# Attention stage of a fused attention and mixture kernel: output transposed on TensorE, decay work by pairs of chunks, chunk factors by transfers

## The chip, the cores and the metric

The kernel runs on one core of one Trainium2 chip. The metric is device time in microseconds (us), the median of several runs.

## The reference

Three layers follow one another, all in float32. The first is a gated linear attention with a complex decay, of 4 batches, 8 heads, 768 time steps and a head dimension of 48. The other two work on the 3072 resulting rows of 384 numbers.

```python
mag = np.sqrt(a_re * a_re + a_im * a_im)
scale = np.minimum(mag, 0.999) / (mag + 1e-06)
a_re_n, a_im_n = (a_re * scale, a_im * scale)
for t in range(S):
    new_re = ar * S_re - ai * S_im
    new_im = ar * S_im + ai * S_re
    kv = np.einsum('bhd,bhe->bhde', k[:, :, t], v[:, :, t])
    S_re, S_im = (new_re + kv, new_im)
    y[:, :, t] = np.einsum('bhd,bhde->bhe', q[:, :, t], S_re)
...
x = y.transpose(0, 2, 1, 3).reshape(B * S, H * D)
h = x @ w_in
x = (h * np.cos(h)) @ w_out
...
e_idx = np.argmax(x @ w_gate, axis=1)   # then one of 8 experts for each row
```

## The kernel before

The order of every engine's work is written out by hand, and semaphores tie the engines together. There are three stages: the attention, the layer with the cosine (8 groups of 384 rows), and the experts (31 slots). The change lies in the first, and in how its result reaches the second.

The attention works on 24 chunks of 128 time steps, 6 for each batch. The decays of a chunk are turned into logarithms and angles, summed along time by a matmul with a triangular matrix, and put back through Exp and Sin as factors on q and k. For each chunk, TensorE (PE) turns k and q in two halves of four heads (`turn`), makes k times v for the state (`outer`), the scores k times q of each head (`score`), and in the next step the output, from the masked scores `aT` and from the state (`output`). VectorE (DVE) copies kT, carries the state, makes the k side and masks the scores; ScalarE (ACT) copies qT and the output; GpSimd (POOL) makes the q side; SyncE (SP) issues the transfers.

The decay work of a whole batch (three pairs of chunks) is done one batch ahead, spread over the six steps of the batch before it by the functions `ahead`. In a log part ACT takes Ln and Exp, DVE inverts; `front_sums` on PE sums the logarithms of a chunk into bank 0, and `decays` on ACT makes the two Exps of it. Then ACT loads the table with the sine, `angle_of` takes Arctan, and for each chunk in turn `phase` (PE, one or two matmuls), `round_phase` (ACT) and `wrap` (DVE) follow one another through the same bank 0; `waves` makes cosine and sine for a pair. The decay across a chunk (`gdec`) comes from `half_sums`, `copy_half_sums`, `middle` and `middle_decays`, once for each batch. Before batch 0 this whole chain runs with nothing beside it.

The output of a chunk has time in its rows. ACT copies it (`copy_y`), PE turns it into columns by three transposes (`turn_rows`), and ACT copies those into `xrow` (`copy_x`), which holds all 24 chunks for the second stage.

```python
last = mm(bank[6][:, h * D:(h + 1) * D], aT[:, h, :], vs[:, n % RING, h * D:(h + 1) * D],
          start=True, stop=(c == 0))
if c > 0:
    last = mm(bank[6][:, h * D:(h + 1) * D], qT[:, n % 2, h, :], state[:, c % 3, h, :],
              start=False, stop=True)
```

Of the kernel before, what the change touches and what calls it, by code (L numbers as in the profile page):

```python
# [26 lines left out]
P = 128  # L27
# [5 lines left out]
LEAST_RE, MOST_RATIO2 = 0.7, 2.0  # L33
# [20 lines left out]
def build(nc, es, q, k, v, a_re, a_im, w_in, w_out, w_gate, w_og, w1, w2, out):  # L54
# [17 lines left out]
    PAIRS = C // 2  # L72
# [18 lines left out]
    least_re = place("least_re", [P, 1])  # L91
    most_ratio2 = place("most_ratio2", [P, 1])
# [9 lines left out]
    ranges = place("ranges", [P, 2, B * PAIRS])  # L102
# [13 lines left out]
    pick_half = place("pick_half", [P, 4 * C - 2])  # L116
    to_next = place("to_next", [2 * C, C])
    big0 = at[0]
    xrow = place("xrow", [P, NT, KC, P])

    batch0 = at[0]
    re = place("re", [P, C, M])
    im = place("im", [P, C, M])
    ld = place("ld", [P, C, M])
    gu = place("gu", [P, C, M])
    eqk = [place("eqk0", [P, 2, C, M]), None]
    W_IN, W_OUT = KC * DF * 4, FC * M * 4
    win_hi = place("win_hi", [P, KC, DF], F32R, offset=batch0)
    win_lo = place("win_lo", [P, KC, DF], F32R, offset=batch0 + W_IN)  # L130
    win_raw = place("win_raw", [P, KC, DF], offset=batch0 + W_IN)
    wout_lo = place("wout_lo", [P, FC, M], F32R, offset=batch0 + 2 * W_IN)
    wout_raw = place("wout_raw", [P, FC, M], offset=batch0 + 2 * W_IN)

    at[0] = trig0 = batch0 + 2 * W_IN + W_OUT
    cosp = place("cosp", [P, C, M])
    sinp = place("sinp", [P, C, M])
    eqk[1] = place("eqk1", [P, 2, C, M])
    wout_hi = place("wout_hi", [P, FC, M], F32R, offset=trig0)  # L140
    after_wout = trig0 + W_OUT
    side0 = at[0]
# [11 lines left out]
    y_row = place("y_row", [P, M])  # L154
    gdec = place("gdec", [2 * D, H, NT])
    state = place("state", [2 * D, 3, H, D])
    stmp = place("stmp", [2 * D, H, D])
    half_sum = place("half_sum", [2 * C, H, 2, D])
    ring0 = arena_end // 32 * 32 - 2 * RING * M * 4
    assert at[0] <= ring0, (at[0], ring0)  # L160
    qs = place("qs", [P, RING, M], offset=ring0)
    ks = place("ks", [P, RING, M], offset=ring0 + RING * M * 4)

    XM = G * M * 4
    xm_at = (ring0, after_wout)
    xm_hi = [place(f"xm_hi{n}", [P, G, KC, P], F32R, offset=xm_at[n]) for n in range(2)]
    xm_lo = [place(f"xm_lo{n}", [P, G, KC, P], F32R, offset=xm_at[n] + XM) for n in range(2)]
    assert after_wout + 2 * XM <= side0

# [8 lines left out]
    assert at[0] <= ring0, (at[0], ring0)  # L179
# [32 lines left out]
    assert at[0] <= ring0  # L212
# [42 lines left out]
    split_dram = nc.dram_tensor("expert_parts", [E, P, 2 * WN], F32, kind="Internal").ap()  # L255
    x2_dram = nc.dram_tensor("x2_rows", [NTOK, M], F32, kind="Internal").ap()
# [13 lines left out]
    re_in = [sem(f"re_in{p}") for p in range(PAIRS)]  # L270
    im_in = [sem(f"im_in{p}") for p in range(PAIRS)]
    re_log = sem("re_log")
    guess = sem("guess")
    guess_product = sem("guess_product")
# [28 lines left out]
    half_sums_done = sem("half_sums_done")  # L303
    half_sums_copied = sem("half_sums_copied")
    middle_sums = sem("middle_sums")
    more_consts = sem("more_consts")
    front = sem("front")
    exps = sem("exps")
# [16 lines left out]
    x_ps = sem("x_ps")  # L325
    x_copied = sem("x_copied")
# [58 lines left out]
    def steps():  # L385

        for n in range(-C, NT):
            b, c = n // C, n % C
            yield n, b, c

    def pair(t, p):

        return t[:, 2 * p:2 * p + 2, :]

    def weights_free(eng):

        eng.wait_ge(trig, NT // 2)
        eng.wait_ge(half_sums_done, B)
        eng.wait_ge(q_ready, LAST_B * C)
        eng.wait_ge(k_ready, LAST_B * C)  # L400
# [13 lines left out]
    def one(t, n):  # L414

        return t[:, bass.ds(n, 1), :].rearrange("p a m -> p (a m)")

# [41 lines left out]
    def _(sp):  # L459

        def load_pair(t, x, landed, b, p):
            for c in (2 * p, 2 * p + 1):
                sp.dma_start(shape3(t[:, c, :]), rows_of(x, b, c)).then_inc(landed[p], 16)
# [15 lines left out]

        for p in range(PAIRS):  # L480
            load_pair(re, a_re, re_in, 0, p)
            load_pair(im, a_im, im_in, 0, p)
        load_qk(0)
        load_qk(1)
        load_v(0)
        load_qk(2)
        load_v(1)
        for kk in range(KC):
# [5 lines left out]
        for n, b, c in steps():  # L494
# [5 lines left out]
            now, nxt = b + 1, b + 2  # L500
            if nxt < B:
                if c == 2:
                    for p in range(PAIRS):
                        sp.wait_ge(size_log, now * PAIRS + p + 1)
                        load_pair(re, a_re, re_in, nxt, p)
                if c >= 4:
                    p = c - 4
                    sp.wait_ge(phase_sum, now * C + 2 * p + 2)
                    load_pair(im, a_im, im_in, nxt, p)
            if c == 0 and 1 <= b + 1 < B:  # L510
                sp.wait_ge(phase_sum, (b + 1) * C)
                load_pair(im, a_im, im_in, b + 1, PAIRS - 1)
            if b == LAST_B:
                if c == 0:
                    weights_free(sp)
                if c < KC:
                    load_win(c)
                else:
                    load_wout(c - KC)
                    if c == C - 1:  # L520
                        load_wout(3)
            if n >= 0 and n + 2 < NT:
                if n >= 1:
                    sp.wait_ge(y_done, n)
                load_v(n + 2)

        sp.wait_ge(beyond_ready, 1)
        sp.wait_ge(x_copied, NT)

        def load_piece(b, n, g, i, t0):
            sp.wait_ge(fb_used, i + 1)
            for kk, p0, size, h, e0 in shares:
                for t, x in ((fa, a_re), (fi, a_im), (fq, q), (fk, k)):
# [6 lines left out]
                             allow_slow_non_contiguous=True).then_inc(fb_in, 16)  # L541
        with sp.If(sp.value_load(beyond[0:1, 0:1], min_val=0, max_val=1)):
            pieces(sp, load_piece)

# [46 lines left out]
        def store_rows(g):  # L591
            sp.wait_ge(x2_copied, G * (g + 1))
            sp.dma_start(x2_dram[bass.ds(g * GT, GT), :].rearrange("(t p) m -> p t m", p=P),
                         x2[:, :, :]).then_inc(x2_stored, 16)
        load_piece_of(0, 0)
# [3 lines left out]
        with sp.Fori(1, NG - 1) as g:  # L599
            split_expert(g)  # L600
            store_rows(g)
# [16 lines left out]
    def _(pool):  # L618
# [5 lines left out]
        nc.gpsimd.memset(least_re[:, :], LEAST_RE)  # L624
        nc.gpsimd.memset(most_ratio2[:, :], -MOST_RATIO2)
# [14 lines left out]
        nc.gpsimd.memset(pick_half[:, :], 0.0).then_inc(more_consts, 1)  # L640
        nc.gpsimd.memset(to_next[:, :], 1.0).then_inc(more_consts, 1)
        pool.wait_ge(consts, 10)
        pool.wait_ge(more_consts, 2)
        nc.gpsimd.tensor_copy(pick_half[:, 2 * C - 2:2 * C], halves[:, :]).then_inc(more_consts, 1)
# [79 lines left out]
    def _(act):  # L724
# [61 lines left out]
        def ahead(b, c, place_in_step):  # L786

            if b + 1 == B:
                return
# [1017 lines left out]
```

## Time and profile before

| what | us |
|---|---|
| three runs | 1213.18, 1220.23, 1222.19 |
| median | 1220.23 |
| profiled execution, device time | 1229.8 |
| its span, first to last instruction | 1228.0 |
| PE busy | 1092.3 (89%) |
| DVE busy | 736.1 (60%) |
| ACT busy | 576.8 (47%) |
| POOL busy | 359.7 (29%) |

The busy shares are averages over three stages with different limits: the attention ends near 414 us, the second stage near 930 us. PE's busy time counts a matmul for as long as it is under way, also when the weight load sets the pace. The granted clock of PE is given as a share of its full speed, 2.4 GHz; it has two levels, 1.0 and 0.5, and a mean over a stretch says how much of it was at the lower one.

### The profile page before, as it was taken

What the parts mean: (1) busy time and instruction counts of PE and PEld (TensorE: products, weight loads), DVE (VectorE), ACT (ScalarE), POOL (GpSimd) and SP (SyncE); (2) the same over time, 40 slices, a digit from 0 to 9 for tenths busy, and PEclk for the clock granted to TensorE, in tenths of its full rate; (3) what the DMA queues carried; (4) which work ended last, traced back from release to release, by engine and by line L of the source; (5) the groups of instructions that cost most, each with busy time, mean ns of one, the idle gap of its engine ahead of it and who ended that gap; (6) DMA issues with size and microseconds to landing.
All of it is one profiled execution on the core that took longest, in us unless ns stands there. A gap on an engine that the chain in (4) does not pass through costs nothing.

```text
span 1228.0 us, 20539 instructions
## 1 busy us (share of the span) xinstructions
PE 1092.3 (89%) x6327; PEld 998.1 (81%) x6328; DVE 736.1 (60%) x1254; ACT 576.8 (47%) x1114; POOL 359.7 (29%) x354
## 2 busy tenths in 40 slices
PE   0688998987999889999999999999559999999996
PEld 0277686787799879999999899999458999999996
DVE  4174465467458598989898899989442222222221
ACT  6464464366433556566557565666202222222221
POOL 0132221123222162635353443536001222222220
PEclk9966985898989899999999999999659999999999
DMA  9123324142245073646455463747477776883110
GB/s 167 26 49 75 65 53 78 33 84 39 40 109 169 18 239 120 227 149 231 139 189 188 140 216 111 250 145 231 134 235 243 253 247 195 259 259 122 38 40 2
DMA packets 190739, 172.13 MB, mean 140 GB/s; under 512 B 133359, under 2 KB 138514, under 8 KB 190288
## 3 DMA queue, kind: packets, MB, share of 16 engines
q1 hardware_dynamic: 186704, 160.49, 44.2%
q0 software_dynamic: 3968, 10.82, 2.8%
q8 instruction: 33, 0.54, 0.2%
q14 instruction: 34, 0.28, 0.1%
HBM read 111.50 MB, written 61.15 MB: 141 GB/s over the span
## 4 chain that ended last, share of the span: by engine, by line
PE 61%; DVE 20%; issue 8%; ACT 6%; DMA 4%; SPq 1%; DVEq 0%; POOL 0%; ACTq 0%; POOLq 0%
PE bank L1770 11%; PE bank L1740 10%; PE bank L1644 9%; PE bank L1633 8%; PE bank L1570 3%; DVE kr L1385 3%; DVE g_lo L1401 3%; DMA wexp<-expert_parts 3%; PE bank L1587 3%; DVE rr L1388 3%; DVE rr L1397 2%; PE bank L1474 2%; PE bank L1584 2%; PE bank L1748 2%; PE bank L1559 1%
## 5 line engine op out<-in xcount | busy, mean ns | idle before, releaser
L1644 PE MATMUL bank<-wout_hi,g_lo 128*128 128x384 f32 x384 | 132.5, 345 | 18.0 <-DVE g_lo L1401 17.5
L681 POOL TENSOR_TENSOR ew_lo<-ew_raw,ew_hi 128x512 fp32r<-128x512 f32 x96 | 139.8, 1456 | 14.8 <-issue 7.0
L679 POOL CAST ew_hi<-ew_raw 128x512 fp32r<-128x512 f32 x96 | 66.8, 696 | 243.4 <-DMA ew_raw<-in_moe_w 243.2
L1633 PE MATMUL bank<-xm_hi,win_lo 128*128 128x384 f32 x384 | 134.5, 350 | 0.0
L1633 PE MATMUL bank<-xm_lo,win_hi 128*128 128x384 f32 x384 | 130.5, 340 | 0.0
L1633 PE MATMUL bank<-xm_hi,win_hi 128*128 128x384 f32 x384 | 130.3, 339 | 0.0
L1644 PE MATMUL bank<-wout_hi,g_hi 128*128 128x384 f32 x384 | 129.9, 338 | 0.0
L1644 PE MATMUL bank<-wout_lo,g_hi 128*128 128x384 f32 x384 | 129.5, 337 | 0.0
L1770 PE MATMUL bank<-wexp,hT_hi 128*128 x496 | 127.5, 338 | 0.0
L994 ACT CAST hT_hi<-bank 128x512 fp32r<-128x512 f32 x62 | 33.4, 590 | 186.1 <-PE bank L1748 186.1
L1740 PE MATMUL bank<-wexp,sT_hi 128*128 x372 | 118.2, 399 | 0.0
L660 POOL TENSOR_TENSOR qe<-qs,eqk 128x384 f32<-128x384 f32 x24 | 24.2, 1009 | 295.9 <-PE bank L1549 172.3
L1391 DVE SCALAR_TENSOR_TENSOR rr<-kr,rr 128x384 f32<-128x384 f32 x128 | 97.5, 762 | 4.4
L1570 PE MATMUL bank<-qT,kT 96*128 96x128 f32 x384 | 97.5, 344 | 2.4 <-ACT qT L842 2.3
L710 POOL DMA_INDIRECT out_rows<-ys,idx_out x31 | 31.5, 1017 | 228.9 <-DVE idx_in L1428 119.4
L1401 DVE TENSOR_TENSOR g_lo<-rr,g_hi 128x384 fp32r<-128x384 f32 x128 | 96.2, 752 | 1.8 <-ACT g_hi L931 1.8
L1644 PEld LDWEIGHTS bank<-wout_hi,g_lo 128*128 128x128 f32 x384 | 72.4, 188 | 26.5 <-DVE g_lo L1401 26.3
L924 ACT ACTIVATE rr<-rr 128x384 f32<-128x384 f32 x128 | 67.4, 526 | 49.8 <-DVE rr L1391 46.5
L1770 PEld LDWEIGHTS bank<-wexp,hT_hi 128*128 128x128 f32 x496 | 90.4, 188 | 0.0
L1770 PE MATMUL bank<-wexp,hT_lo 128*128 x248 | 86.4, 349 | 1.4 <-DVE hT_lo L1441 1.2
L1397 DVE TENSOR_TENSOR rr<-rr,bank 128x384 f32<-128x384 f32 x128 | 70.0, 547 | 23.8 <-ACT rr L926 23.1
L1441 DVE TENSOR_TENSOR hT_lo<-bank,hT_hi 128x512 fp32r<-128x512 f32 x62 | 40.0, 686 | 72.8 <-ACT hT_hi L994 72.8
(205 smaller groups left out, 2570.1 us busy)
## 6 DMA issues: line engine op xcount, KB each, us to landing
wexp<-expert_parts SPq DMA_DIRECT2D x96, 512.0 KB, 4.7
ew_raw<-in_moe_w SPq DMA_DIRECT2D x96, 256.0 KB, 3.1
expert_parts<-ew_hi SPq DMA_DIRECT2D x96, 256.0 KB, 2.1
expert_parts<-ew_lo SPq DMA_DIRECT2D x96, 256.0 KB, 2.5
re<-in_a_re SPq DMA_DIRECT2D x24, 192.0 KB, 3.9
im<-in_a_im SPq DMA_DIRECT2D x24, 192.0 KB, 3.8
qs<-in_q SPq DMA_DIRECT2D x24, 192.0 KB, 3.6
ks<-in_k SPq DMA_DIRECT2D x24, 192.0 KB, 3.9
```

The lines of the kernel that those rows point to most:

```text
L679: nc.gpsimd.tensor_copy(ew_hi[:, i % PB, :], ew_raw[:, i % PB, :]).then_inc(piece_hi, 1)
L681: nc.gpsimd.tensor_tensor(ew_lo[:, i % PB, :], ew_raw[:, i % PB, :], ew_hi.bitcast(F32)[:, i % PB, :], ALU.subtract).then_inc(piece_split, 1)
L924: nc.scalar.activation(r, r, ACT.Abs).then_inc(red_abs, 1)
L1391: nc.vector.scalar_tensor_tensor(out=r, in0=k_now, scalar=-TURN_LO, in1=r, op0=ALU.mult, op1=ALU.add).then_inc(red2, 1)
L1397: nc.vector.tensor_tensor(r, r, bank[f % HB][:, 0:GT], ALU.mult).then_inc(g_full, 1)
L1401: nc.vector.tensor_tensor(g_lo[:, f % 2, :], rr[:, f % HB, :], g_hi.bitcast(F32)[:, f % 2, :], ALU.subtract).then_inc(g_ready, 1)
L1441: nc.vector.tensor_tensor(hT_lo[:, hf * 4:hf * 4 + 4, :].rearrange("p f t -> p (f t)"), bank[5 + hf][:, :], hT_hi.bitcast(F32)[:, hf * 4:h ...
L1570: last = mm(bank[3 + hf][:, at_h * P:(at_h + 1) * P], kT[:, h, :], qT[:, n % 2, h, :], start=True, stop=True)
L1633: last = mm(bank[f % HB][:, 0:GT], w[:, kk, f * P:(f + 1) * P], x[par][:, :, kk, :], start=(m == 0), stop=(m == len(parts) - 1))
L1644: last = mm(bank[4 + t][:, 0:M], a[:, f % 2, t * P:(t + 1) * P], w[:, f, :], start=(f == 0 and m == 0), stop=(f == FC - 1 and m == 2))
L1740: last = mm(bank[1 + hf][:, :], x[:, kk, :], weights(at_e, part, kk * F2 + hf * 512, 512), start=(kk == 0 and m == 0), stop=(kk == KC - 1 ...
L1770: last = mm(bank[3 + par][:, 0:M], x[:, f, :], weights(at_e, part, W1N + f * M, M), start=(f == 0 and m == 0), stop=(f == FC2 - 1 and m == 2))
```

## The change

Three parts of the attention are written anew.

- The output is made transposed: v and the state are the weights (48 columns), the masked scores and qT are streamed (128 columns). Even heads write rows 0 to 47 of bank 6 and odd heads rows 64 to 111, so a pair of heads stands side by side in the array's columns. `turn_rows` and `copy_x` go. ACT copies the bank (`copy_y`), SP stores it into a DRAM tensor of columns (`store_rows_of`), and the second stage loads its groups from there (`load_group`), the splits being by 128 columns of x instead of by chunk.
- The decay work is pipelined by pairs of chunks (d, called a duo below), in every pair of steps: an odd step has the log part of some duos (`log_step`), an even one the sines (`wave_step`). Each pair of steps loads both ACT tables. Sums alternate between banks 0 and 7. The first step of the pipeline is 7 ahead of chunk 0.
- The factors across a chunk come by transfers: the last row of one Exp, the first row of the other and the first row of the log decay are stored into DRAM (`decay_rows`, three transfers a duo) and read back as columns (`decay_columns`, six transfers a duo, each of 768 single elements); ACT takes an Exp of one of them (`first_decays`) and DVE two small products (`between_chunks`).

The two checks on the input's range move from ACT to DVE, as reductions over 768 elements.

```diff
-            last = mm(bank[6][:, h * D:(h + 1) * D], aT[:, h, :], vs[:, n % RING, h * D:(h + 1) * D],
-                      start=True, stop=(c == 0))
-            if c > 0:
-                last = mm(bank[6][:, h * D:(h + 1) * D], qT[:, n % 2, h, :], state[:, c % 3, h, :],
-                          start=False, stop=True)
...
+            for i in range(HH):
+                if i % 2 == 0:
+                    pe.wait_ge(masked, 2 * n + i // 2 + 1)
+                for h in (2 * i, 2 * i + 1):
+                    rows = slice(h % 2 * P // 2, h % 2 * P // 2 + D)
+                    last = mm(bank[6][rows, i * P:(i + 1) * P], vs[:, n % RING, h * D:(h + 1) * D], aT[:, h, :],
+                              start=True, stop=(c == 0))
                 if c > 0:
+                    for h in (2 * i, 2 * i + 1):
+                        rows = slice(h % 2 * P // 2, h % 2 * P // 2 + D)
+                        last = mm(bank[6][rows, i * P:(i + 1) * P], state[:, c % 3, h, :], qT[:, n % 2, h, :],
+                                  start=False, stop=True)
...
-            for kk in range(KC):
-                last = nc.tensor.transpose(bank[7][:, kk * P:(kk + 1) * P], y_row[:, kk * P:(kk + 1) * P],
-                                           ident[:, :])
...
+        def decay_rows(d):
+
+            sp.wait_ge(exps, 2 * d + 2)
+            for part, row in enumerate((eqk[P - 1:P, d % DEC, :, 0, :], eqk[0:1, d % DEC, :, 1, :],
+                                        ld[0:1, d % AHEAD, :, :])):
+                sp.dma_start(rows_dram[d:d + 1, part, :, :], row).then_inc(rows_out, 16)
+
+        def decay_columns(d):
+
+            sp.wait_ge(rows_out, 48 * (d + 1))
+            for part, t in enumerate((end_q, mid_k, first_d)):
+                for s in range(2):
+                    sp.dma_start(t[s * D:(s + 1) * D, 2 * d:2 * d + 2, :],
+                                 rows_dram[d, part, :, :].rearrange("c (h d) -> d c h", h=H),
+                                 allow_slow_non_contiguous=True).then_inc(rows_back, 16)
...
+        def log_step(n):
+
+            d = (n + 3) // 2
             if n >= 0:
                 copy_q(n, 0)
...
+            elif d - 1 < ND:
+                logs_now()
+            if 0 <= d - 1 < ND:
+                first_decays(d - 1)
+            if 0 <= d < ND:
+                shrink_of(d)
             if n >= 0:
                 copy_q(n, 1)
+            if 0 <= d + 2 < ND:
+                guess_inverse(d + 2)
+            if 0 <= d + 1 < ND:
+                size_of(d + 1)
+            if 0 <= d < ND:
+                decays(2 * d)
+                decays(2 * d + 1)
             if n >= 1:
                 copy_y(n - 1)
+            if 0 <= d < ND:
+                waves_now()
+                angle_of(d)
...
+        for n in steps():
             if n >= 0:
                 turn(n, 0)
+            ahead(n, 0)
+            if n >= 0:
+                if n % C < C - 1:
                     outer(n)
                 turn(n, 1)
+            if n >= 1:
+                output(n - 1)
+            ahead(n, 2)
+            if n >= 0:
+                for h in range(H):
                     score(n, h)
+            ahead(n, 3)
```

On PE, a step of the kernel before in which logarithms are summed, from its second half turn on; the last three rows alternate with the sum until all eight heads are done (`aT` are the masked scores, `vs` v, `ld` the log decays):

```order
L1542 MATMUL bank<-ident,kf 96x128 x4
L1549 MATMUL bank<-ident,qf 96x128 x4
L1474 MATMUL bank<-ld,from_mid 128x384
L1584 MATMUL bank<-vs,aT 128x48
L1587 MATMUL bank<-state,qT 128x48
L1570 MATMUL bank<-qT,kT 128x128
```

In the kernel after, from the sum in an odd step over the first half turn of the even step to the even step's first phase matmuls, its outer product and its output:

```order
L1489 MATMUL bank0<-ld_81,from_mid_68 128x384
L1553 MATMUL bank3<-qT_90,kT_91 128x128 x4
L1553 MATMUL bank4<-qT_90,kT_91 128x128 x4
L1489 MATMUL bank7<-ld_81,from_mid_68 128x384
L1525 MATMUL bank1<-ident_49,kf_88 96x128 x4
L1532 MATMUL bank2<-ident_49,qf_87 96x128 x4
L1498 MATMUL bank0<-im_74,upto_turns_66 128x384
L1500 MATMUL bank0<-gu_82,carry_last_67 128x384
L1542 MATMUL bank5<-vs_89,kf_88 96x48 x8
```

Outputs and scores are apart now, and the phase matmuls stand ahead of the outer product and the second half turn. On ACT, in the step of a batch where the tables change, before:

```order
L758 ACTIVATE eqk1_87<-bank0 128x384 [waits front]
L759 ACTIVATE eqk1_87<-bank0 128x384
L819 ACT_TABLE_LOAD
L768 ACTIVATE im_76<-im_76 128x768 x3
L848 COPY y_row_97<-bank6 128x384 [waits x_ps,y_done]
L773 ACTIVATE gu_78<-bank0 128x384 [waits phase_sum]
L842 COPY qT_94<-bank2 96x512 [waits y_done,qT_ps]
L852 COPY xrow_74<-bank7 128x384 [waits x_ps]
```

And after, in an odd step, behind its copy of qT and its first table load:

```order
L804 ACTIVATE first_d_96<-first_d_96 96x16 [waits rows_back]
L787 ACTIVATE gu_82<-ld_81,log_tiny_52 128x768 [waits log_mag]
L827 COPY qT_90<-bank2 96x512 [waits y_done,qT_ps]
L773 ACTIVATE ld_81<-re_73 128x768 [waits trig,rows_out,re_in3]
L775 ACTIVATE gu_82<-ld_81 128x768 [waits re_log]
L783 ACTIVATE gu_82<-gu_82,unit_51 128x768 [waits ratio_square]
L797 ACTIVATE eqk_79<-bank0 128x384 [waits k_ready,rows_out,q_ready,front]
L798 ACTIVATE eqk_79<-bank0 128x384
L797 ACTIVATE eqk_79<-bank7 128x384 [waits k_ready,rows_out,q_ready,front]
L798 ACTIVATE eqk_79<-bank7 128x384
L834 COPY yT_93<-bank6 128x512 [waits x_stored0,y_done]
L853 ACT_TABLE_LOAD
```

A wait for the transfers (`rows_back`) now stands at the head of every odd step on ACT, and the second table load and the Arctan behind it come after the Exps of both chunks.

## Rows read from the trace of the kernel before

**Rows 1.** Windows by stage; busy time of each engine, PE's granted clock, DMA share

```profile
64.00:164.00 100.00, 88.32 (x528) 75.56 (x528) 55.23 (x78) 53.71 (x88) 22.34 (x18) 0.76 0.34 65
164.00:262.00 98.00, 87.46 (x532) 75.14 (x532) 53.03 (x75) 49.73 (x84) 21.83 (x19) 0.77 0.32 61
262.00:348.00 86.00, 74.56 (x525) 64.24 (x525) 52.07 (x75) 49.52 (x84) 21.80 (x18) 0.90 0.24 46
348.00:414.00 66.00, 61.41 (x489) 60.15 (x488) 43.37 (x62) 20.73 (x35) 13.73 (x13) 0.86 0.40 120
```

**Rows 2.** Timeline of PE: first turn, last chunk's turn, first matmul of stage two

```profile
64.12 1.02 PE L1542 MATMUL bank<-ident,kf 128*96 128x128 f32 x4 [0.31 <-DVE kf L1242]
...
398.68 0.60 PE L1542 MATMUL bank<-ident,kf 128*96 128x128 f32 x4
...
413.82 0.67 PE L1633 MATMUL bank<-xm_hi,win_lo 128*128 128x384 f32 x1
```

**Rows 3.** Timeline of ACT: its first work on the first loaded pair

```profile
4.70 0.94 ACT L731 ACTIVATE gu<-re,least_re 128x768 f32<-128x768 f32 x1 [0.72 <-DMA re<-in_a_re]
```

**Rows 4.** Groups of PE in time: passes at the full clock, then at the lower

```profile
241.27 0.81 PE L1499 MATMUL bank<-im,upto_turns 128*128 128x384 f32 x2
...
379.96 1.48 PE L1559 MATMUL bank<-vs,kf 128*96 128x48 f32 x16
382.48 0.61 PE L1542 MATMUL bank<-ident,kf 128*96 128x128 f32 x4 [1.04 <-DVE kT L1248]
...
383.37 0.32 PE L1584 MATMUL bank<-vs,aT 128*128 128x48 f32 x2
...
384.04 0.32 PE L1584 MATMUL bank<-vs,aT 128*128 128x48 f32 x2
...
169.95 0.50 PE L1584 MATMUL bank<-vs,aT 128*128 128x48 f32 x2
...
171.23 0.50 PE L1584 MATMUL bank<-vs,aT 128*128 128x48 f32 x2
```

**Rows 5.** Groups of DVE, 164 to 262 us: busy time, mean ns, idle before

```profile
L1248 DVE COPY kT<-bank 96x512 f32<-96x512 f32 x13 | 8.9, 683 | 15.3 <-PE bank L1542 15.3
...
L1238 DVE TENSOR_TENSOR ke<-ks,eqk 128x384 f32<-128x384 f32 x6 | 6.1, 1013 | 0.0
L1241 DVE TENSOR_TENSOR kf<-ke,cosp 128x384 f32<-128x384 f32 x6 | 4.7, 788 | 0.2
L1267 DVE TENSOR_TENSOR state<-stmp,gdec 96x384 f32<-96x384 f32 x4 | 4.0, 997 | 0.1
L1174 DVE SCALAR_TENSOR_TENSOR gu<-gu,bank 128x384 f32<-128x384 f32 x6 | 3.3, 555 | 12.4 <-ACT gu L773 12.4
L1242 DVE TENSOR_TENSOR kf<-ke,sinp 128x384 f32<-128x384 f32 x6 | 3.3, 549 | 0.0
...
L1161 DVE SCALAR_TENSOR_TENSOR ld<-ld,gu 128x768 f32<-128x768 f32 x3 | 2.8, 946 | 0.0
```

**Rows 6.** Groups of ACT, the same stretch

```profile
L842 ACT COPY qT<-bank 96x512 f32<-96x512 f32 x12 | 6.9, 576 | 10.8 <-PE bank L1549 10.8
L758 ACT ACTIVATE eqk<-bank 128x384 f32<-128x384 f32 x6 | 3.0, 492 | 8.5 <-PE bank L1474 8.4
...
L768 ACT ACTIVATE im<-im 128x768 f32<-128x768 f32 x3 | 2.3, 835 | 0.0
L819 ACT ACT_TABLE_LOAD x1 | 1.3, 1283 | 0.0
```

**Rows 7.** DMA queue of the same stretch (packets, MB, share of 16 engines); a small load

```profile
q1 hardware_dynamic: 31360, 5.93, 31.5%
...
wg<-in_moe_w_gate SPq DMA_DIRECT2D x3, 4.0 KB, 1.9
```

**Rows 8.** Timeline of PE: a wait and what ended it

```profile
186.42 0.64 PE L1542 MATMUL bank<-ident,kf 128*96 128x128 f32 x4 [2.58 <-DVE kf L1242]
...
187.66 2.55 PE L1559 MATMUL bank<-vs,kf 128*96 128x48 f32 x16
```

More of the change, by code:

```diff
@@ L385, in steps, with duo, of_chunk @@
     def steps():
[L387 to L400, printed above, removed]
+        for n in range(1 - 2 * AHEAD, NT):
+            yield n
+    def duo(t, d, ring):
+        return t[:, d % ring, :, :]
+    def of_chunk(t, n, ring):
+        return t[:, n // 2 % ring, n % 2, :]
     def pieces(eng, emit, begin=None):
@@ L498, in _ @@
                 load_qk(n + RING)
[L500 to L521, printed above, removed]
+            if n % 2 == 0 and 0 <= (n + 2) // 2 < ND:
+                decay_columns((n + 2) // 2)
+            d = (n + 9) // 2
+            if n % 2 == 1 and AHEAD <= d < ND:
+                sp.wait_ge(phase_sum, 2 * (d - AHEAD) + 2)
+                sp.wait_ge(ratio_most, d - AHEAD + 1)
+                load_duo(re, a_re, re_in, d)
+                load_duo(im, a_im, im_in, d)
+            if 14 <= n < 14 + KC:
+                load_win(n - 14)
+            if n == 21:
+                sp.wait_ge(phase_sum, NT)
+                for part in range(4):
+                    load_wout(part)
+            if n == 22:
+                sp.wait_ge(x_stored[0], 64)
+                sp.wait_ge(x_stored[1], 32)
+                load_group(0, 0)
             if n >= 0 and n + 2 < NT:
@@ L896, in _ @@
+        for n in steps():
+            if n % 2 == 1:
+                log_step(n)
+            else:
+                wave_step(n)
+            if 20 < n:
+                high_win(n - 21, 0)
+                high_win(n - 21, 1)
+        act.wait_ge(q_ready, NT)
+        act.wait_ge(k_ready, NT)
+        high_wout(0)
+        act.wait_ge(x_in[0], 16)
+        for kk in range(KC):
+            high_rows(0, kk)
         copy_y(NT - 1)
-        copy_x(NT - 1)
         def piece_size(b, n, g, i, t0):
@@ L938, in chunk, with group @@
                 turns(n + 2, f + 2)
-        def group(g, par, first=False, last=False):
+        def group(g, par, x_landed, first=False, last=False):
             for i in range(FC):
@@ L1604, in _ @@
+            last.then_inc(y_done, 1)
+        for n in steps():
             if n >= 0:
                 turn(n, 0)
-                if n >= 2:
-                    turn_rows(n - 2)
-                if c < C - 1:
+            ahead(n, 0)
+            if n >= 0:
+                if n % C < C - 1:
                     outer(n)
                 turn(n, 1)
-            ahead(b, c, 0)
-            for h in range(H):
-                if n >= 1:
-                    output(n - 1, h)
-                if n >= 0:
-                    score(n, h)
-                if h % 2 == 1:
-                    ahead(b, c, 1 + h // 2)
```

719 lines of the change are left out of this document (317 added, 402 removed).

## Prediction, made before the changed kernel was run

> **What bounds the kernel now.** I began with the windows by stage, since the change lies in the attention alone. Before the first chunk stand 64.1 us in which only decay work runs (first turn, [rows 2]). Then 18 chunks with decay work beside them take 100, 98 and 86 us a batch, 15.8 us a chunk; the last batch, which has none, takes 66 with its tail, 11 a chunk [rows 1]. Stage two begins at 413.8 [rows 2]. In the batches with decay work PE is busy for 88% of the time, but its clock is granted at 0.76, 0.77 and 0.90: so 38% of this time, (1 - 0.81) / 0.5, goes at the lower level. The timelines of PE, DVE and ACT show why: each waits in turn for another, and after such a wait the array is slow. A wait of 2.58 us for k [rows 8] is followed by sixteen passes that take 2.55, where 1.48 is the price at the full clock [rows 4]. No engine is at its limit: DVE is busy for 53 us of 98, ACT for 50 [rows 1]. What counts is the chain that goes round among the engines, and the clock along it.
>
> **Prices.** A head's six passes start 0.67 apart at the full clock, 112 ns a pass, and 1.28 at the lower, 213 ns [rows 4]. Streams of 48 and 128 columns average the same there, so the weights of 128 columns set the pace. A matmul of 384 columns takes 0.65 (0.81 less a tail of 0.16 by which a burst's end lies behind its last issue), an outer product 1.32 (1.48 less the tail), a half turn of k and q 0.89 (382.48 to 383.37) [rows 4]. At the lower clock each doubles. ACT and DVE are in [rows 5, 6].
>
> **The part before chunk 0.** It now needs two duos' logs instead of three pairs' and waits for fewer sums. Step by step from the first landed data at 4.7 [rows 3]: Ln and Exp of 0.83 each, inverse and ratio on DVE (three of 0.95), square: 10. The next duo lands near 10.5 (estimate: six loads more are issued ahead of it), and in the written order its Ln, Exp and inverse come before the first duo's size: 17.4 after the first's log sum. Two more of 0.95 bring the logs to 19.3, a sum at the lower clock to 21, the Exps to 23, table (1.28) and Arctan to 25, two phases with rounding and wrap to 31, cosine and sine to 34. Then square, table, the tiny Exp, the next duo's shrink and log: 38.4; its two sums at the lower clock delay the first turn to 41.5. Against 64.1 this is 22.6 us less.
>
> **A pair of steps.** From the end of an odd step's first half turn, at the full clock:
> (a) to the sums: copy of qT 0.58, table 1.28, Exp of 16 elements 0.2 (between 0 and the 0.49 of 384), two products of 16 (each between 0 and 0.55; 0.15 taken), copy of kT 0.68, the state's add 0.55 and product 1.00, log decay 0.95: 5.5. Beside it PE does outer product, half turn and output, 1.32 + 0.89 + 1.79 = 4.0, which is hidden.
> (b) sum, eight scores (16 passes), sum: 0.65 + 1.79 + 0.65 = 3.1.
> (c) two Exps 0.98, copy of the output 0.58, table 1.28, Arctan 0.83: 3.7. PE has only a half turn to do here and idles for some 3 us.
> (d) the even step, in PE's order: phase 1.3, outer product 1.32, half turn 0.89, output 1.79, phase 1.3: 6.6; then rounding 0.49, wrap 0.56, k side 1.01 + 0.79 + 0.55 = 2.35, half turn 0.89: together 10.9.
> With five tails of 0.16 the sum is D = 24 us. DVE's own work, now 53 us for six chunks, 17.7 a pair [rows 1], and 19.6 with two new reductions at 0.95 each (as the other passes over 768 elements), lies beside it, and so do the removed `turn_rows` and half sums; the second table load is on the chain, as counted. At the lower clock (b) gains 3.1, (d) 7.5, and (a) 2.5, since PE's 8.0 then stick out over 5.5: 13 more, D = 37. With the 38% of [rows 1], D = 24 + 13 x 0.38 = 28.9: 14.5 a chunk, hardly less than the 15.8 of now.
>
> The output's price is the open one. Serial, 32 passes by the row are 3.58 a chunk, as now, since each streams 128 columns; if the two heads of a pair run side by side it is 1.79. No row shows two matmuls at once. I take the half: the pairs share neither weights, columns nor output rows, and [rows 1] show weight loads busy beside matmuls for most of the time, so that the array does two things at once already.
>
> **The sum.** Steps 0 to 20 have decay work: 10.5 pairs. Steps 21 and 22 take 10 each as the last batch's now (348 to 398.7 for five, [rows 1, 2]), and step 23 with its tail 12: now 15.1 [rows 2], less 3 for two shorter outputs. The attention then ends at 41.5 + 10.5 x 28.9 + 32 = 377 instead of 413.8: 37 us less. The profiled execution would go from 1229.8 to 1193. It stands 9.6 above the median, so I take the saving off the median: 1220 - 37 = 1183. Stage two costs nothing new: splits of the same size; its loads of 576 KB land while a group of some 60 us runs, and if one were late it would be a wait of a few us a group. D decides: the gain is nil at D = 32.4.
>
> **Rivals.**
> *Serial output.* Then D is 26 at the full clock and 44 at the lower, and PE, which has more to do, idles less; with a third at the lower clock D = 32, the end comes at 413 and the time stays near 1219 (1193 to 1250 for a share of 0.2 to 0.5). For it: no row of now has two matmuls at once. What the Trainium skill, TensorEngine Tiling (Array Packing), section Tiling Modes, says bears on this: tiles of the array load and multiply in parallel, but a change of tiling mode drains the engine. By it the half holds, less two drains a chunk; nothing in this trace shows either.
> *Transfers late, slower than before.* Six transfers a duo bring 4608 single elements, 288 for each of 16 DMA engines. The rows they read leave near 12.5 in the pair of steps and land 2 later (a small load takes 1.9, [rows 7]); after stores and loads queued ahead on SP they go out near 18. ACT waits for them at the head of the next odd step, at D + 2 = 31; behind this wait are queued its shrink, the other copy of qT and the Exps, so DVE's log, PE's sums and scores wait too. With 2 us of latency 11 us are left: 38 ns an element. Now 192 bytes take 0.315 x 98 us x 16 / 31360 = 15.8 ns [rows 1, 7], and 4 bytes should not take more. The gain is gone at 50 ns, and from 54 ns on it is slower by over 1%; 80 ns would give D = 41 and 1310 us. The Trainium skill, DMA: Bandwidth & Descriptors, Rules for kernel authors, advises against it: a last dimension that isn't contiguous becomes one descriptor an element. The packets of 192 bytes agree that the count decides, 16 ns for 0.2 KB; the single element no row shows.
> *The clock.* The idle 3 us in (c), and a shorter one behind the k side, come in every pair of steps. Now a wait of 2.58 was enough to lose the clock [rows 8]. If over half of the time is at the lower level, D = 30.5 and more, 1200 to 1240; a share of 0.74 would make it slower by 1%. Against it: outputs and scores in long runs of 128 columns leave no weights to wait for. If less than a fifth, D is under 26.6 and the time under 1159.
>
> **Chances.** Forecast, halves with a share of 0.2 to 0.5 (1159 to 1200): 0.42. Faster than that: 0.08. Serial output: 0.27, spread about 1219. Transfers late: 0.10. Clock over half low: 0.13. About 1%, 12 us, is what a measurement tells here. Faster by more: 0.42 + 0.08, a quarter of the serial case (0.07) and a third of the clock's (0.04): 0.61. Slower: transfers 0.10, a third of serial 0.09, a third of the clock's 0.04: 0.23. Within: 0.16. The range leaves out the best case (0.08) below 1158 and above 1245 the transfers and the worst serial and clock cases (0.12).
>
> **What would show it.** PE's first turn near 41.5; pairs of steps of about 29 us; the four output passes of a pair of heads in 0.22 us or so instead of 0.45 (v alone); PE waiting for Arctan some 3 us in each even step; ACT's table load followed by the tiny Exp without a wait; stage two as long as now. I am wrong if ACT waits there for DMA, if output passes start 112 ns apart, or if the clock of the attention is under 0.7.

## The result, and the profile after

| | before | after |
|---|---|---|
| median, us | 1221.21 (4 runs, 1213.18 to 1225.82) | 1155.72 (4 runs, 1148.69 to 1159.6) |
| ratio to before, 95% interval | | 0.9464 [0.9395, 0.9532] |
| profiled execution, us | 1229.8 | 1154.77 |

The kernel is 65 us faster by the medians, where 37 were forecast; 1155.72 lies 2 us below the range of 1158 to 1245, with single runs on either side of its edge. The two profiled executions are 75 us apart, since that of before lay 8.6 above its median. The windows of after by stage (busy time of each engine, granted clock, DMA share), cut at the first turn, at the last step but two, at the first matmul of stage two and at the routing:

```profile
0.00:40.17 40.17, 10.29 (x14) 4.04 (x15) 22.71 (x29) 24.24 (x33) 8.75 (x22) 1.00 0.77 138
40.17:307.78 267.61, 201.02 (x1659) 167.16 (x1659) 192.58 (x286) 160.62 (x244) 72.77 (x61) 0.93 0.55 96
307.78:343.81 36.03, 24.01 (x257) 21.68 (x257) 27.51 (x43) 16.88 (x25) 6.61 (x7) 0.91 0.39 128
343.81:804.37 460.56, 436.79 (x2521) 426.99 (x2521) 410.24 (x676) 287.52 (x610) 204.47 (x196) 0.98 0.55 186
804.37:1152.90 348.53, 315.35 (x1695) 283.90 (x1695) 100.95 (x266) 79.71 (x157) 63.58 (x62) 0.94 0.54 173
```

The first turn comes 24.0 us earlier than in [rows 2]; from there to stage two it takes 303.6 us instead of 349.7, 46.1 less; stage two takes 460.6 instead of 467.1, stage three 348.5 instead of 347.1. That is the 75. Ahead of the first turn the clock's 1.00 says little: the first two sums ran at the lower clock's price, four passes in 2.90 us where [rows 4] have two in 0.81.

```profile
18.57 2.90 PE L1489 MATMUL bank<-ld,from_mid 128*128 128x384 f32 x4 [18.57 <-DVE ld L1189]
```

Against [rows 1] two columns moved in a way that a simple reading wouldn't expect: PE is busy for 75% of the attention's main part instead of 88%, and yet its clock is granted at 0.93 instead of 0.76, 0.77 and 0.90.

One pair of steps at the full clock, on PE's timeline (start, duration, in brackets the idle time ahead and what ended it):

```profile
270.49 0.60 PE L1525 MATMUL bank<-ident,kf 128*96 128x128 f32 x4
...
274.24 0.91 PE L1498 MATMUL bank<-im,upto_turns 128*128 128x384 f32 x2 [2.72 <-ACT im L808]
...
275.64 1.48 PE L1542 MATMUL bank<-vs,kf 128*96 128x48 f32 x16
...
277.93 0.42 PE L1569 MATMUL bank<-aT,vs 128*48 128x128 f32 x4
278.18 0.39 PE L1574 MATMUL bank<-qT,state 96*48 96x128 f32 x4
278.40 0.39 PE L1569 MATMUL bank<-aT,vs 128*48 128x128 f32 x4
...
284.08 0.64 PE L1525 MATMUL bank<-ident,kf 128*96 128x128 f32 x4 [0.91 <-DVE kf L1228]
...
291.00 0.91 PE L1489 MATMUL bank<-ld,from_mid 128*128 128x384 f32 x2 [2.11 <-DVE ld L1189]
...
294.18 0.60 PE L1525 MATMUL bank<-ident,kf 128*96 128x128 f32 x4
```

Four passes of a head pair start 0.22 us after the last four (278.18, 278.40), where two took 0.22 before [rows 4]: the two heads run side by side. PE waits 2.72 us for Arctan. The pair takes 23.69 us, and the passes behind the wait of 2.72 are at the full clock (outer product 1.48); in [rows 8] the same outer product took 2.55 behind a wait of 2.58. This pair and the one ahead of it, by windows:

```profile
246.40:270.49 24.09, 18.13 (x156) 14.99 (x155) 18.07 (x27) 14.32 (x22) 6.97 (x6) 0.93 0.55 111
270.49:294.18 23.69, 17.59 (x157) 14.57 (x156) 15.59 (x25) 12.86 (x20) 7.54 (x6) 1.00 0.43 69
```

The one ahead has a short stretch at the lower clock at its start, where a batch begins (its first phase is one matmul, L1495), and leaves it within five us:

```profile
250.16 0.91 PE L1495 MATMUL bank<-im,upto_turns 128*128 128x384 f32 x2 [2.72 <-ACT im L808]
...
252.43 1.05 PE L1525 MATMUL bank<-ident,kf 128*96 128x128 f32 x4
...
255.15 0.52 PE L1569 MATMUL bank<-aT,vs 128*48 128x128 f32 x4
255.50 0.39 PE L1574 MATMUL bank<-qT,state 96*48 96x128 f32 x4
```

ACT does not wait for the transfers, here or at any other of the twelve duos: its tiny Exp follows the table load at once.

```profile
211.25 1.28 ACT L850 ACT_TABLE_LOAD   x1
212.54 0.22 ACT L804 ACTIVATE first_d<-first_d 96x16 f32<-96x16 f32 x1
```

At the end of the attention stage two waits for DVE's splits of the weights and of the first rows, 5.5 us behind the last output:

```profile
336.99 2.35 DVE L1260 TENSOR_TENSOR win_lo<-win_raw,win_hi 128x1024 fp32r<-128x1024 f32 x2
...
339.26 1.75 DVE L1266 TENSOR_TENSOR wout_lo<-wout_raw,wout_hi 128x1536 fp32r<-128x1536 f32 x1
...
340.93 1.49 DVE L1271 TENSOR_TENSOR xm_lo<-xm_raw,xm_hi 128x384 fp32r<-128x384 f32 x3
...
343.81 0.69 PE L1604 MATMUL bank<-xm_hi,win_lo 128*128 128x384 f32 x1 [5.51 <-DVE range L1398]
```

So the pair at the full clock is as forecast, and the share of the time at the lower clock is not. The experiments ask what holds it.

### The profile page after: what moved, and what is told of

Its sections match the earlier page's. It is cut to its first block, busy times and chain, and to the rows that moved or that the text cites. A ratio compares the mean times of both kernels' runs of the same rounds, so it can differ in the third digit from the quotient of the medians.

```text
span 1152.9 us, 20296 instructions
## 1 busy us (share of the span) xinstructions
PE 987.5 (86%) x6143; PEld 903.8 (78%) x6144; DVE 754.0 (65%) x1297; ACT 569.0 (49%) x1066; POOL 356.2 (31%) x347
## 4 chain that ended last, share of the span: by engine, by line
PE 65%; DVE 15%; ACT 10%; issue 6%; DMA 4%; DVEq 0%; POOL 0%; SPq 0%; ACTq 0%; POOLq 0%
PE bank L1615 12%; PE bank L1604 12%; PE bank L1741 11%; PE bank L1711 11%; DMA wexp<-expert_parts 3%; PE bank L1553 2%; PE bank L1719 2%; DVE kr L1404 2%; DVE g_lo L1420 2%; PE bank L1489 2%; DVE rr L1407 2%; DVE rr L1416 2%; PE bank L1542 2%; PE bank L1498 2%; ACT L850 1%
## 5 line engine op out<-in xcount | busy, mean ns | idle before, releaser
L722 POOL TENSOR_TENSOR ew_lo<-ew_raw,ew_hi 128x512 fp32r<-128x512 f32 x96 | 136.1, 1418 | 14.9 <-issue 7.1
L1410 DVE SCALAR_TENSOR_TENSOR rr<-kr,rr 128x384 f32<-128x384 f32 x128 | 101.2, 791 | 4.4
L701 POOL TENSOR_TENSOR qe<-qs,eqk 128x384 f32<-128x384 f32 x24 | 26.7, 1112 | 225.0 <-PE bank L1532 192.7
L1420 DVE TENSOR_TENSOR g_lo<-rr,g_hi 128x384 fp32r<-128x384 f32 x128 | 88.6, 692 | 1.8 <-ACT g_hi L949 1.8
L1404 DVE TENSOR_SCALAR kr<-kr 128x384 f32<-128x384 f32 x128 | 80.3, 627 | 5.8 <-ACT kr L936 5.7
L936 ACT ACTIVATE kr<-bank 128x384 f32<-128x384 f32 x128 | 62.4, 488 | 41.6 <-PE bank L1604 41.5
```

Source lines behind the costliest of these rows:

```text
L722: nc.gpsimd.tensor_tensor(ew_lo[:, i % PB, :], ew_raw[:, i % PB, :], ew_hi.bitcast(F32)[:, i % PB, :], ALU.subtract).then_inc(piece_split, 1)
L936: nc.scalar.activation(kr[:, f % 2, :], bank[f % HB][:, 0:GT], ACT.Copy, scale=1.0 / TURN, bias=MAGIC).then_inc(k_round, 1)
L1404: nc.vector.tensor_scalar(k_now, k_now, MAGIC, None, ALU.subtract).then_inc(k_int, 1)
L1410: nc.vector.scalar_tensor_tensor(out=r, in0=k_now, scalar=-TURN_LO, in1=r, op0=ALU.mult, op1=ALU.add).then_inc(red2, 1)
L1420: nc.vector.tensor_tensor(g_lo[:, f % 2, :], rr[:, f % HB, :], g_hi.bitcast(F32)[:, f % 2, :], ALU.subtract).then_inc(g_ready, 1)
```

## Experiments

Two theories of the clock. A: it hangs on what the output makes the array do, in each pass; before, 128 columns were loaded and 48 streamed, now 48 are loaded and 128 streamed, two heads at once. B: it hangs on the waits of the chain, as I had read [rows 8], and pipelining by pairs made them harmless.

**The output alone, in the kernel before.** Pairs of heads stand where heads stood, between the scores; all else is as before.

```diff
-            last = mm(bank[6][:, h * D:(h + 1) * D], aT[:, h, :], vs[:, n % RING, h * D:(h + 1) * D],
+            for h in (2 * i, 2 * i + 1):
+                rows = slice(h % 2 * P // 2, h % 2 * P // 2 + D)
+                last = mm(bank[6][rows, i * P:(i + 1) * P], vs[:, n % RING, h * D:(h + 1) * D], aT[:, h, :],
...
-                if n >= 1:
-                    output(n - 1, h)
+                if n >= 1 and h % 2 == 0:
+                    output(n - 1, h // 2)
```

> The kernel before with one part of the change alone: the output is made transposed, two heads of a pair side by side, in the place where it stood; the row transposes and copies behind it stay as they were, and so work on a tile of another layout (the result is not the reference's). Theory A, what the array streams sets its clock: 32 passes that load 128 columns and stream 48 become 32 that stream 128, two at once; the granted clock from the first turn to the end of the third batch rises from 0.81 to 0.90 or more, a chunk takes about 12.2 us instead of 15.8 (13.1 at the full clock, less 1.8 for the output, times 1.08), the time is near 1155. Theory B, the waits of the chain set the clock: it stays at 0.78 to 0.84, a chunk takes 13.7 at least, the time is near 1182. If the output is hidden behind other engines, both lose 30 us of this: 1190 and 1220, and the clock still tells them apart.

Measured: 1188.22 us (1178.07 to 1196.01), 0.9787 [0.9709, 0.9866] of before. From the first turn to stage two:

```profile
63.45:368.94 305.49, 265.53 (x2066) 198.21 (x2066) 202.43 (x286) 174.26 (x293) 79.24 (x67) 0.92 0.37 80
```

Its clock is 0.92 (0.82 in the same stretch of before), and 0.90 where decay work runs, with the old order of the chain. That is theory A; the time fits the case in which the output is hidden behind other engines, for which 1190 was expected. The profile is of the fastest of its four runs, 1178.07, so its clock stands at the upper end.

**Serial halves, in the kernel after.**

```diff
-            for i in range(HH):
...
-                for h in (2 * i, 2 * i + 1):
...
+            for at_i, h in enumerate((0, 2, 4, 6, 1, 3, 5, 7)):
...
+                i, rows = h // 2, slice(h % 2 * P // 2, h % 2 * P // 2 + D)
```

> The kernel after with the even heads' outputs first and the odd heads' behind them, so that no two matmuls that stand next to one another lie in different halves of the array's columns. If side by side is what makes it half price, the 32 passes take 3.6 us instead of 1.8. Hidden in odd steps, on the path in even ones: a pair of steps takes 27.2 instead of 25.4, the time is near 1175; 1195 if both steps pay. Theory A (what streams sets the clock): the clock stays at 0.9 or more, since all passes still stream 128 columns. If the order makes no difference, the time is the changed kernel's within 5 us and the halves overlap for another reason.

Measured: 1185.97 us (1183.37 to 1191.83), 0.9752 [0.9689, 0.9815] of before and 30 above the changed kernel.

```profile
255.72 0.38 PE L1571 MATMUL bank<-qT,state 96*48 96x128 f32 x2
255.94 0.42 PE L1568 MATMUL bank<-aT,vs 128*48 128x128 f32 x4
256.16 0.43 PE L1571 MATMUL bank<-qT,state 96*48 96x128 f32 x4
256.43 0.38 PE L1568 MATMUL bank<-aT,vs 128*48 128x128 f32 x2
```

Two passes take 0.22 us now. Only at the seam, where the last even head and the first odd one are neighbours, do four share 0.22 (255.94 and 256.16). So the order of issue makes the half price, and it was worth 30 us. Where these go shows in one pair of steps at the full clock, its even and its odd step, first of the changed kernel and then of this one:

```profile
146.67:160.26 13.59, 9.96 (x89) 8.06 (x87) 8.52 (x15) 7.61 (x12) 0.00 (x0) 1.00 0.52 74
160.26:171.36 11.10, 8.53 (x85) 7.40 (x86) 9.84 (x15) 8.29 (x13) 7.26 (x6) 1.00 0.65 126
```

```profile
149.81:164.75 14.94, 11.31 (x89) 9.41 (x87) 9.75 (x16) 7.61 (x12) 0.00 (x0) 1.00 0.48 68
164.75:175.83 11.08, 9.88 (x84) 8.76 (x85) 9.82 (x15) 8.28 (x13) 7.24 (x6) 1.00 0.64 125
```

The even step alone pays, 1.35 us, and the odd one hides it, as the first case had it. Over 10.5 pairs that is some 14 us; beside the rest of the 30 stands the clock, 0.90 here (first window of the next experiment) and 0.93 there.

**The old operands, in the kernel after.**

```diff
-                    last = mm(bank[6][rows, i * P:(i + 1) * P], vs[:, n % RING, h * D:(h + 1) * D], aT[:, h, :],
-                              start=True, stop=(c == 0))
...
+                last = mm(bank[6][:, h * D:(h + 1) * D], aT[:, h, :], vs[:, n % RING, h * D:(h + 1) * D],
+                          start=True, stop=(c == 0))
```

and the same for the state and qT.

> The kernel after with the output's operands as in the kernel before: masked scores and qT are loaded as weights of 128 columns, v and the state are streamed, 48 columns; the copy and the stores behind it work on a tile of another layout (the result is not the reference's). The 32 passes take 3.6 us by the row, as in the serial experiment, but stream 48 columns instead of 128. Theory A: the clock of the attention falls to about 0.8, a pair of steps takes 26 + 18 x 0.38 = 33 us, the time is near 1235. Theory B (the waits set the clock, and pipelining by pairs removed the bad ones): the clock and the time are those of the serial experiment, 1175 to 1195.

Measured: 1204.68 us (1202.22 to 1207.98), 0.9895 [0.9838, 0.9951] of before. It has as many passes as the serial kernel, at the same pace (two in 0.22 us at the full clock), in the same place, with the same wait for Arctan, and takes 19 us more. The attention of the serial kernel, and of this one:

```profile
40.28:376.31 336.03, 269.00 (x1914) 227.72 (x1914) 221.33 (x328) 177.81 (x268) 80.98 (x68) 0.90 0.48 90
```

```profile
39.96:395.38 355.42, 294.09 (x1914) 260.39 (x1915) 220.52 (x328) 177.82 (x268) 79.29 (x68) 0.83 0.45 85
```

The clock is 0.90 in the one and 0.83 in the other. They part most at the beginning of a batch. PE's timeline there in the serial kernel, which comes back to the full clock with the first output passes:

```profile
265.70 1.65 PE L1495 MATMUL bank<-im,upto_turns 128*128 128x384 f32 x2 [2.72 <-ACT im L808]
...
271.92 0.52 PE L1571 MATMUL bank<-qT,state 96*48 96x128 f32 x2
272.27 0.38 PE L1568 MATMUL bank<-aT,vs 128*48 128x128 f32 x2
```

And with the old operands, which stays at the lower one through all of its output (0.63 where 0.39 is the full price) and the phase behind it; such a stretch is PE without a wait, 17.00 us busy of 17.00 at a clock of 0.50:

```profile
278.84 1.65 PE L1495 MATMUL bank<-im,upto_turns 128*128 128x384 f32 x2 [2.68 <-ACT im L808]
...
290.74 0.63 PE L1570 MATMUL bank<-state,qT 96*128 96x48 f32 x2
291.17 1.61 PE L1498 MATMUL bank<-im,upto_turns 128*128 128x384 f32 x2
```

```profile
101.20:118.20 17.00, 17.00 (x72) 15.05 (x73) 4.43 (x8) 3.20 (x6) 0.00 (x0) 0.50 0.41 58
```

Theory B falls: it wanted the same clock in both. Theory A has the sign, but 1235 was too much: the clock is 0.83 and not 0.8, and the time 30 below.

**Fill of the wait for Arctan**, in the kernel after (`FILL` is 11):

```diff
+                        pe.wait_ge(exps, 2 * d + 1)
+                        for _ in range(FILL if n >= 2 else 0):
+                            mm(bank[0][:, M:M + P], ident[:, :], ident[:, :], start=True, stop=True)
                         phase(2 * d)
```

> The kernel after with eleven more matmuls of 128 by 128 (22 passes, some 2.4 us, into unused columns of bank 0, read by nobody) in PE's wait for Arctan in each even step. They do no work of the kernel. If idle time of the array is the second thing that takes its clock, beside what it streams, the granted clock from the first turn to step 21 rises from 0.93 to 0.98 or more, a pair of steps takes 24 us instead of 25.4, and the time is 12 to 15 us below the changed kernel's: near 1142. If the lower stretches come from something else (the thin steps at a batch's edges), clock and time stay, 1152 to 1160. If the matmuls are not hidden, it is slower by up to 10 x 2.4 us.

Measured: 1147.57 us (1142.56 to 1150.17), 0.9415 [0.9337, 0.9493] of before, an interval that overlaps the changed kernel's: 8 us by the medians, unclear. From the first turn to stage two its profile is 3.2 us shorter than the changed kernel's (303.64, the second and third window at the start):

```profile
40.40:340.84 300.44, 247.37 (x2134) 211.28 (x2134) 220.45 (x328) 177.49 (x268) 79.37 (x68) 0.95 0.53 101
```

PE's timeline behind a batch's first output:

```profile
210.72 1.64 PE L1490 MATMUL bank<-ld,from_mid 128*128 128x384 f32 x2 [3.08 <-DVE ld L1190]
```

The clock rises from 0.93 to 0.95 and not to 0.98: with the wait for Arctan filled, no lower stretch stands behind it any more, and six of the seven waits of 2.1 to 3.1 us for the log decay have one beside them (3.08 us here, behind an output without the state), where in the changed kernel four of the seven had. Waits count, then, but for little as long as the output is of the new form.

**Columns twice**, in the kernel after: six more transfers of single elements a duo.

```diff
                 for s in range(2):
+                    sp.dma_start(again[s * D:(s + 1) * D, part, 2 * d:2 * d + 2, :],
+                                 rows_dram[d, part, :, :].rearrange("c (h d) -> d c h", h=H),
+                                 allow_slow_non_contiguous=True).then_inc(rows_back, 16)
                     sp.dma_start(t[s * D:(s + 1) * D, 2 * d:2 * d + 2, :],
...
-            act.wait_ge(rows_back, 96 * (d + 1))
+            act.wait_ge(rows_back, 192 * (d + 1))
```

> The kernel after with each of the six column transfers of a duo issued twice, the second into an unused tile, and ACT waiting for all twelve: 9216 single elements a duo instead of 4608. My rival said that slow transfers would stall ACT at the head of an odd step. If the transfers have room, ACT's tiny Exp still follows the table load at once, or waits under 2 us, and the time is within 1% of the changed kernel's: 1150 to 1167. If an element cost 38 ns or more, or SP's issues (some 0.55 us each, six more) push the last columns behind ACT's need, a pair takes 2 to 4 us more: 1176 to 1196.

Measured: 1162.49 us (1160.93 to 1165.35), 0.9559 [0.9482, 0.9636] of before, 7 above the changed kernel. ACT waits once, before chunk 0, and for none of the eleven duos behind:

```profile
36.72 0.21 ACT L808 ACTIVATE first_d<-first_d 96x16 f32<-96x16 f32 x1 [1.79 <-DMA first_d<-decay_rows]
```

The queue from 40 to 340 us (packets, MB, share of 16 engines), of after and of this kernel:

```profile
q1 hardware_dynamic: 160046, 29.81, 52.6%
```

```profile
q1 hardware_dynamic: 211435, 29.83, 61.7%
```

An added element costs (0.617 - 0.526) x 300 us x 16 / 51389 = 8.5 ns of an engine, where the rival needed 50. Late transfers are out, with room for twice as many. Of the 7 us 1.8 are the one wait; no run isolates the rest, beside which the attention's clock is 0.91 instead of 0.93.

**Turns first.** If the pair is a chain, its waits can be filled with work. On PE outer product and second half turn go ahead of the phase, ACT copies qT ahead of its table load, and DVE takes its inverse and reductions behind the copy of kT:

```diff
             if n >= 0:
                 turn(n, 0)
-            ahead(n, 0)
-            if n >= 0:
                 if n % C < C - 1:
                     outer(n)
                 turn(n, 1)
+            ahead(n, 0)
```

> The kernel after with the wait for Arctan filled: in even steps outer product and second half turn stand ahead of the first phase on PE, ACT copies the first half of qT ahead of its table load, and DVE copies kT ahead of the inverse and the reductions. If PE's wait of 2.7 us in each pair of steps is on the path, a pair takes 2.2 to 2.7 less, 10 pairs 22 to 27 us, the time is near 1131. Rival: the pair is bound by DVE, busy for 21 of 26 us in a pair with the state's carry; then the wait only moves, and the gain is under 8 us (1148 or more).

Measured: 1132.24 us (1128.22 to 1135.63), 0.9315 [0.9262, 0.9368] of before. The wait for Arctan is down to a us, and the clock is 0.95:

```profile
203.21 0.91 PE L1502 MATMUL bank<-im,upto_turns 128*128 128x384 f32 x2 [1.00 <-ACT im L808]
```

```profile
40.44:319.61 279.17, 217.83 (x1914) 181.76 (x1915) 222.28 (x328) 177.78 (x268) 80.69 (x68) 0.95 0.57 109
```

24 us less than the changed kernel, as its attention is in the profile (279.17 instead of 303.64): the wait was on the path, and DVE, busy for 222 of 279 us, is not yet the bound.

**Log decay ahead of the state's carry** on DVE, on top of that:

```diff
             if n >= 0:
                 copy_k(n, 1)
-                if n % C < C - 1:
-                    carry_state(n)
             if 0 <= d < ND:
                 log_decay(d)
+            if n >= 0:
+                if n % C < C - 1:
+                    carry_state(n)
```

> The kernel with the turns first, and the log decay ahead of the state's carry alone. Gain of 0.7 to 1.2 us in each of ten pairs if the sums' wait for it is on the path: 1120 to 1125. No gain, 1129 to 1135, if DVE's sum of work binds the odd step.

Measured: 1121.43 us (1117.95 to 1122.21), 0.9206 [0.9131, 0.928] of before: 11 less. The time is that of the first case; the trace bears it out only in part. The sums' wait for the log decay is shorter (first line, of the kernel with the turns first, and second, the same step here), and PE waits for the k side instead, at the head of the next step (third line):

```profile
195.79 0.91 PE L1493 MATMUL bank<-ld,from_mid 128*128 128x384 f32 x2 [1.59 <-DVE ld L1189]
```

```profile
193.04 0.91 PE L1494 MATMUL bank<-ld,from_mid 128*128 128x384 f32 x2 [0.39 <-DVE ld L1189]
...
197.35 0.64 PE L1530 MATMUL bank<-ident,kf 128*96 128x128 f32 x4 [0.95 <-DVE kf L1228]
```

```profile
40.25:316.58 276.33, 220.21 (x1915) 182.00 (x1915) 222.51 (x328) 177.87 (x268) 80.43 (x68) 0.94 0.58 110
```

From the first turn to stage two it takes 276.33 us instead of 279.17: 2.8 of the 11. The stages behind, which the edit leaves alone, are 3.6 us shorter in this profile too, so part of the 11 is not the edit's. What the sums win the k side mostly loses, which was the mechanism of the case without a gain.

**And the tail**, on top of both: the splits of the input weights in waits of steps 22 and 23 (on ACT of steps 21 to 23), and `low_wout(0)` behind the release of stage two.

```diff
+            if n == NT - 1:
+                low_win(1, 0)
+                low_win(1, 1)
+                low_win(2, 0)
             if n >= 0:
                 mask(n, 0)
                 mask(n, 1)
...
-            if 20 < n:
-                low_win(n - 21, 0)
-                low_win(n - 21, 1)
-        low_wout(0)
+        low_win(2, 1)
...
         nc.vector.memset(range2[:, 0:1], 0.0).then_inc(x_final, 1)
+        low_wout(0)
```

> The kernel with the turns first, with two more edits: DVE makes the log decay ahead of the state's carry in odd steps, and the splits of the stage-two weights at the end of the attention are moved into waits of steps 21 to 23 (one split of the output weights behind the release of stage two). If the last sums wait for the log decay (0.7 to 1.6 us in each odd step) and stage two waits for the splits (5.5 us, and two waits of 3 us for kT behind them), it gains 4 to 12 and 6 to 9: near 1116. Rival: only the tail gains, 1124; the odd steps are bound by DVE's sum of work, so that what the sums win the k side loses.

Measured: 1113.15 us (1111.06 to 1113.92), 0.9148 [0.9076, 0.922] of before, the best version here: 43 us below the changed kernel. Stage two begins at 304.66 instead of 316.58, behind a wait of 2.85 instead of 5.51:

```profile
304.66 0.50 PE L1619 MATMUL bank<-xm_hi,win_lo 128*128 128x384 f32 x1 [2.85 <-DVE range L1413]
```

## Why the prediction was right in most of its steps and wrong in one term

*The part before chunk 0* was right: first turn at 40.17, forecast 41.5, with its sums at the lower clock's price as assumed.

*The pair at the full clock* was right: (a) 5.4 without the state's carry and 6.0 to 7.0 with it (5.5, which had the carry in it, so the link came out up to 1.5 short), (b) 267.30 to 270.49, 3.2 (3.1), (c) 270.49 to 274.24, 3.7 (3.7), (d) 10.9 from there to the end of the next half turn (10.9). Pairs with a clock of 1.00 take 23.7 to 24.7, the last one, with less decay work, 22.8; D = 24 was forecast.

*The output at half price* was right, and shown by the serial kernel. The Trainium skill, TensorEngine Tiling (Array Packing), section Tiling Modes, has tiles work in parallel: the runs agree, with the bound that only neighbours in the order of issue did. The drain it tells of could be the gap of 0.1 us ahead of the output (277.39 + 0.44 to 277.93) and the one behind it; no run shows that it is.

*D = 24 + 13 x 0.38 is the step that failed.* I carried the share of the lower clock over from the kernel before, as if it belonged to the chain. It is 0.14, (1 - 0.93) / 0.5. From the first turn to step 21 it takes 267.6 us, 25.5 for each of 10.5 pairs instead of 28.9: 36 us, nearly all of the 38 by which the profiled saving of 75 exceeds the 37. The case of a share under a fifth is what came, and I gave it 0.08. What was wrong behind it was the reading of [rows 8], a wait of 2.58 "enough to lose the clock". Waits of that size stand in the changed kernel too: of eighteen of 1.9 to 3.1 us from the first turn to step 21, nine had a stretch at the lower clock beside them and nine had none. And the kernel before lost its clock, once at least, in the midst of work: PE was busy for 5.60 of 5.60 us at the full clock, and then the price of two output passes went from 0.39 to 0.63.

```profile
161.70:167.30 5.60, 5.60 (x58) 5.40 (x57) 1.24 (x2) 3.67 (x7) 2.95 (x3) 1.00 0.76 143
```

```profile
166.85 0.39 PE L1587 MATMUL bank<-state,qT 96*128 96x48 f32 x2
...
167.69 0.63 PE L1587 MATMUL bank<-state,qT 96*128 96x48 f32 x2
```

The four kernels that differ by the output's form and by the order of the decay work (the second in the first row has no row transposes), with their clock from the first turn to stage two and their median:

| | decay work by batches | by pairs |
|---|---|---|
| old output | 0.82, 1221 us | 0.83, 1205 us |
| new output | 0.92, 1188 us | 0.93, 1156 us |

The form moves the clock by 0.10 in either order, the order by 0.01 in either form. Each clock in the table is that of one profiled run. Over all runs on record, and over the whole kernel, the clock lies at 0.919 to 0.934 and 0.914 to 0.923 in the first row, at 0.940 to 0.952 and 0.943 to 0.954 in the second: the two rows of the table don't overlap, and the two orders within a row do. Nor does the new order save much behind the first turn: there the attention takes 303.64 us with the new output instead of 305.49, and 355.42 with the old one instead of 349.70, so by these profiles most of what the order brings is the 24 us ahead of chunk 0. Of the form's 0.10, 0.07 come with the operands (0.83 to 0.90 in the serial kernel) and 0.03 with two heads side by side.

*The last steps* were forecast at 32 and took 36.0, step 23 with its tail 17.9 instead of 12: the splits on DVE that I had left in "its tail" wait behind the last mask. *Stage two* costs nothing, as said. That it is 6.5 us shorter wasn't forecast; the kernel with the output alone, which has the stage two of before, takes 460.7 there too, so the new loads don't account for it.

*The rivals.* Serial output and late transfers are refuted for this kernel, and serial output, where the order of issue forces it, gives 1186 and not 1219, with a share of 0.2 at the lower clock (0.90) instead of the third in that sum. The Trainium skill, DMA: Bandwidth & Descriptors, section Rules for kernel authors, advises against a last dimension that isn't contiguous: one descriptor an element is what the count of packets shows (160046), but at 8.5 ns each they are no bound here. The idle time in (c), that I feared for the clock, cost its own length and little more: filling it with idle work gave 8 us by the medians, inside the noise, filling it with the kernel's own work 24.

## What to carry to other kernels

The share of TensorE's lower clock isn't a property of a chain of waits that can be carried over to a changed kernel: ask first what the change makes the array do in each pass, and give the clock of the best pair and of the worst as the two ends of the range. When a chain goes round among engines, price its links at the full clock, as here to within 1.5 us, and then look which waiting engine has work of its own that may go first: two reorderings and a tidied tail were worth 43 us, two thirds of what the whole change brought. Look in the trace where a wait goes that such a step takes away: one of the two reorderings mostly moved it. Matmuls in different halves of the array's columns shared their time here only where they stood next to one another in the order of issue.

## What the hardware showed that I had not expected

A busy PE may stay at the lower level: with the old operands 17.00 us of 17.00 behind the first batch's wait for Arctan, and 16.70 of 16.70 there in each of the next two. It may also fall to it without a wait (5.60 of 5.60 us busy in the kernel before). The Trainium skill, TensorE: Matmul & The Clock Gate, section What's actually happening, says that activity releases the throttle; here 17.00 us of full busy time had not yet released it. The serial kernel, with as many passes at the same pace, left the lower level with its first output passes. Its output passes load 48 columns and stream 128 instead of the reverse; by which of the two the clocks differ, or by something else that goes with them, stays open.

Of the ten waits of 2.72 us for Arctan in the changed kernel four had a stretch at the lower clock beside them, three of these at the beginning of a batch. A single element of four bytes cost 8.5 ns of a DMA engine, where the mean packet of 189 bytes took 15.8 in the kernel before.
